# Dispatch, routing and zero store of a three-layer kernel put in another order

## What was changed

- In the narrow path of attention, tiles 0 and 3 of x are transposed after the last scores and tiles 6 and 9 before the last heads; the tiles' order is now 0, 3, 6, 9, 1, 4, ... (`X_ORDER`).
- In the dispatch each engine does the chain's step first: the transposes of the exponentials (dT) come before the last four tiles, `d_tok` is stored before `sum_rep`, the exponentials are read from the bank itself, and the copy of the logits (lT) with its transposes comes last. The products with x wait for the tiles of each of three steps, not for all twelve, and go to bank 6.
- In the routing the one-hot products (`row_hot`, `tile_hot`) come after two of the four split products, not after all four. The first two tiles' combine weights are spread to four groups of rows by products with `ident` (`spread_first`), not by a copy on ScalarE and a transpose.
- The output is zeroed by one store in the second layer, not by two in attention. The first sum waits for it. Units 6 to 8 are loaded under earlier conditions (unit 8 in two halves), for which the bias of two heads and a block of scratch change place in the arena; the second expert's down weights (`down1`) wait for the first two fetches, and the third's (`down2`) goes ahead of `up3`, behind the zero store and the first sum.

```diff
     FIRST = 4
+    DIRECT = 2
     ROW = SLOTS + E
...
     DURING = 4
+    EARLY_HALF = 5
     RING2 = 4
...
     AHEAD_KEY = 1.0e6
+    X_ORDER = [r * TPG + t for t in range(TPG) for r in range(NG)]
     QK_DMAS, V_DMAS = 16 * 4, 16
...
         def halves(n):
-            return 2 if n > 2 * E + RING2 else 1
+            return 2 if n > 2 * E + RING2 or n == EARLY + 2 else 1
         def loaded(n):
...
                 for h in range(halves(n)):
-                    if h:
+                    if h and n == EARLY + 2:
+                        sp.wait_ge(heads_ready, UPB * B)
+                    elif h:
                         sp.wait_ge(unit_loaded[slot_of(n)], loaded(n) - 16)
...
                     load_unit(UNIT_AFTER.index(p))
-                if p in ZERO_AFTER:
-                    sp.wait_ge(zeros_made, 1)
-                    part = ZERO_AFTER.index(p)
-                    first, end = [TT * n // len(ZERO_AFTER) for n in (part, part + 1)]
-                    sp.dma_start(out.rearrange("(n p) d -> p n d", p=P)[:, first:end, :],
-                                 zero_row[:].unsqueeze(1).to_broadcast([P, end - first, DM])).then_inc(rows_zeroed, 16)
                 if p < 0:
...
                                  noise.rearrange("(g p t) e -> p g (t e)", t=TPG, p=P)).then_inc(small_loaded, 16)
-            sp.wait_ge(heads_ready, UPB * B - QB)
             sp.wait_ge(qk_transposed, 3 * NPAIR)
             down1, up2, down2, up3, down3, up4 = range(2 * E + RING2 - 1, 2 * E + RING2 + 5)
-            order = [*range(EARLY, down1), up2, down1, up3, down2, *range(down3, 4 * E)]
-            sums_before = {down3: 1, up4: 3}
+            order = [*range(EARLY, down1), up2, down1, down2, up3, *range(down3, 4 * E)]
+            sums_before = {down2: 1, down3: 2, up4: 3}
             for n in order:
                 m = before_unit(n)
+                if n == EARLY + 1:
+                    sp.wait_ge(logits_ready, 2 * (UPB * B - QB))
                 if n == EARLY + 2:
-                    sp.wait_ge(heads_ready, UPB * B)
+                    sp.wait_ge(heads_ready, UPB * B - QB)
                 if n == EARLY + DURING:
                     sp.wait_ge(part_ready, 1)
-                if n == up3:
-                    sp.wait_ge(c4_ready, 1)
+                if n == down1:
+                    sp.wait_ge(first_arrived[0], 16)
+                    sp.wait_ge(first_arrived[1], 16)
+                if n == down2:
+                    sp.wait_ge(first_arrived[FIRST - 1], 16)
+                    sp.wait_ge(zeros_made, 1)
+                    sp.dma_start(out[0:N].rearrange("(n p) d -> p n d", p=P),
+                                 zero_row[:].unsqueeze(1).to_broadcast([P, TT, DM])).then_inc(rows_zeroed, 16)
                 if n in sums_before:
...
             pool.wait_ge(tables_ready, 1)
-            pool.wait_ge(rows_zeroed, 16 * len(ZERO_AFTER))
             def tile(i, k, j=None):
                 if j is not None:
-                    pool.wait_ge(c4_ready, i + FIRST)
+                    pool.wait_ge(c4_ready, i + (FIRST - DIRECT))
                     turn()
...
                 turn()
+                pool.wait_ge(rows_zeroed, 16)
                 pool.wait_ge(out_added, 16 * i + ZEROED)
...
             act.wait_ge(logitsT_ready, 1)
-            def store_x(t):
-                act.wait_ge(x_ready, t + 1)
-                copy(x_sb[:, t, :], bank[t % 4][:]).then_inc(x_stored_act, 1)
-            for t in range(0, 8, 2):
-                store_x(t)
+            def store_x(n):
+                act.wait_ge(x_ready, n + 1)
+                copy(x_sb[:, X_ORDER[n], :], bank[n % 4][:]).then_inc(x_stored_act, 1)
+            for n in range(0, 6, 2):
+                store_x(n)
             act.wait_ge(col_max_stored, 1)
-            nc.scalar.activation(dT, lT, ACT.Exp, bias=col_neg_max, scale=1.0, accum_out=d_sum).then_inc(dT_stored, 1)
-            for t in range(8, TT, 2):
-                store_x(t)
+            nc.scalar.activation(dT, bank[4][:, 0:TG], ACT.Exp, bias=col_neg_max, scale=1.0, accum_out=d_sum).then_inc(dT_stored, 1)
+            for n in range(6, TT, 2):
+                store_x(n)
             act.wait_ge(part_ready, 1)
-            copy(part, bank[0][:]).then_inc(part_stored, 1)
+            copy(part, bank[6][:]).then_inc(part_stored, 1)
             for e in range(E):
...
                 copy(w_lo[0][:, c, :], REST_BANK[c % 2][:]).then_inc(w_rest_stored, 1)
-            for c in range(REST):
+            for c in range(REST // 2):
                 split_low(c)
             store_g(1)
+            for c in range(REST // 2, REST):
+                split_low(c)
             def place_first(n):
                 act.wait_ge(first_arrived[n], 16)
-                if n:
+                if n > DIRECT:
                     act.wait_ge(c4T_ready, n)
...
                 nc.scalar.activation(hidden_of(hT_hi, half), h_banks[half][:, :, 0:FR], ACT.Relu).then_inc(h_hi_stored[half], 1)
-            for n in range(2):
-                place_first(n)
             for half in range(2):
...
             vec.tensor_copy(col_neg_max, bank[7][:, P:P + 1]).then_inc(col_max_stored, 1)
-            for t in range(5, TT, 2):
-                store_x(t)
-            dve.wait_ge(dT_stored, 1)
-            vec.tensor_copy(sum_rep, d_sum.to_broadcast([P, P]))
+            for n in range(5, 8, 2):
+                store_x(n)
             dve.wait_ge(d_tok_ready, 1)
             vec.tensor_copy(d_tok, bank[6][:, 0:TG]).then_inc(d_tok_stored, 1)
+            dve.wait_ge(dT_stored, 1)
+            vec.tensor_copy(sum_rep, d_sum.to_broadcast([P, P])).then_inc(sum_stored, 1)
+            for n in range(9, TT, 2):
+                store_x(n)
+            vec.tensor_copy(lT, bank[4][:, 0:TG]).then_inc(logitsT_stored, 1)
             dve.wait_ge(part_ready, 1)
...
                 vec.tensor_tensor(row_hot[:, :, own], row_rep[:, :, own], each(row_h[:], P, own), ALU.is_equal).then_inc(hot_ready, 1)
-            for c in range(REST, REST + 2):
-                split_low(0, c)
+            split_low(0, REST)
             dve.wait_ge(slots_routed, 1)
...
             vec.scalar_tensor_tensor(add_i[:], slot_token, -1.0, spare_row, ALU.add, ALU.add).then_inc(tables_ready, 1)
-            for c in range(REST + 2, FC):
+            for c in range(REST + 1, FC):
                 split_low(0, c)
...
                     mm(bank[1][:, 0:P], ident[:], ident[:], start=True, stop=True)
+            def transpose_x(n):
+                if n >= 4:
+                    pe.wait_ge(x_stored_vec if n % 2 else x_stored_act, (n - 4) // 2 + 1)
+                for c in range(DC):
+                    last = transpose(bank[n % 4][:, c * P:(c + 1) * P], xT[:, X_ORDER[n], c, :])
+                last.then_inc(x_ready, 1)
             def transpose_qk(s, j, n, o=bank[0]):
...
                         scores(g)
+                    if g == GROUPS:
+                        pe.wait_ge(qk_stored, 3 * NPAIR)
+                        pe.wait_ge(logits_ready, 2 * UPB * B)
+                        pe.wait_ge(out_bank_free, GROUPS // B + 2)
+                        for n in range(2):
+                            transpose_x(n)
+                    if g == GROUPS + LAG:
+                        pe.wait_ge(out_bank_free, GROUPS - 1 + 2)
+                        for n in range(2, 4):
+                            transpose_x(n)
                     if g >= LAG + 1:
...
                         transpose_qk((p + 1) % 2, gi, n)
-            def transpose_x(t):
-                if t >= 4:
-                    pe.wait_ge(x_stored_vec if t % 2 else x_stored_act, (t - 4) // 2 + 1)
-                for c in range(DC):
-                    last = transpose(bank[t % 4][:, c * P:(c + 1) * P], xT[:, t, c, :])
-                last.then_inc(x_ready, 1)
-            pe.wait_ge(out_bank_free, GROUPS)
-            for t in range(2):
-                transpose_x(t)
             pe.wait_ge(out_bank_free, GROUPS + 2)
...
             last.then_inc(logitsT_ready, 1)
-            for t in range(2, 4):
-                transpose_x(t)
             pe.wait_ge(logits_max_ready, 1)
             transpose(bank[7][0:1, 0:P], col_max).then_inc(group_max_ready, 1)
+            transpose_x(4)
+            pe.wait_ge(max_row_stored, 1)
+            mm(bank[7][:, P:P + 1], max_neg_row[0:1].rearrange("o g s -> o (g s)"), ones[0:1, 0:1],
+               start=True, stop=True).then_inc(col_max_ready, 1)
+            for n in range(5, 8):
+                transpose_x(n)
+            pe.wait_ge(dT_stored, 1)
+            for t in range(TPG):
+                last = transpose(bank[6][:, t * P:(t + 1) * P], dT[:, t * P:(t + 1) * P])
+            last.then_inc(d_tok_ready, 1)
+            for n in range(8, TT):
+                transpose_x(n)
+            pe.wait_ge(d_tok_stored, 1)
+            for t in range(TPG):
+                pe.wait_ge(x_stored_act, 2 * (t + 1))
```

(92 more changed lines are left out.)

## The computation

```python
x = attention(q, k, v)          # 2 x 8 heads x 768 x 64, keys: first 8 and the last 96; x is 1536 x 512
logits = x @ phi                                    # soft layer, 8 experts x 4 slots
d = softmax(logits, axis=0)                         # dispatch, over the tokens
slot_out[e] = relu((d.T @ x)[e] @ w1[e]) @ w2[e]    # 4 rows of each expert
x = softmax(logits, axis=1) @ slot_out              # combine: rank 32
noisy = x @ w_gate + log1p(exp(x @ w_noise)) * noise
top2 = the two largest of each row; weights = softmax over the two
out[row] += weight * relu(x[row] @ w1b[e]) @ w2b[e] # second layer, routed
```

## The kernel as it stood

| | before |
|---|---|
| median of three runs | 392.18 us (390.24 to 393.48) |
| profiled execution, its own time | 387.2 us |
| its span | 385.5 us |
| granted TensorE clock, mean | 0.974 |
| PE busy | 354.3 us, 92% |
| DVE, ACT, POOL busy | 191.8, 168.5, 214.4 us |
| bytes moved | 88.87 MB, mean 231 GB/s |

### Its profile

One profiled execution on the slowest core, in us unless ns is written; L12 is line 12 of the kernel. 1 busy time (PEld: TensorE's weight loads), 2 busy tenths in 40 slices (PEclk: granted clock), 3 DMA queues, 4 the chain that ended last, 5 costly groups with the idle time before them and its releaser, 6 DMA issues.

```text
span 385.5 us, 8691 instructions
## 1 busy us (share of the span) xinstructions
PE 354.3 (92%) x2904; PEld 253.9 (66%) x2904; DVE 191.8 (50%) x640; ACT 168.5 (44%) x437; POOL 214.4 (56%) x422
## 2 busy tenths in 40 slices
PE   7688899999888999878999999999999999999990
PEld 7465677776563444635777777777777777777770
DVE  2899999999462011384362634525426327253210
ACT  3567688887241100151552725425336236353310
POOL 4756777787401050013267758668676676757641
PEclk9999999999997999989899999999999999999996
DMA  9989899999999999995878889859868752423542
GB/s 172 244 232 319 233 235 274 288 300 363 401 399 345 378 398 393 397 404 204 274 200 219 205 253 262 254 141 194 245 142 246 196 115 32 57 32 34 56 48 35
DMA packets 71993, 88.87 MB, mean 231 GB/s; under 512 B 41632, under 2 KB 42128, under 8 KB 71952
## 3 DMA queue, kind: packets, MB, share of 16 engines
q1 hardware_dynamic: 66464, 79.84, 63.4%
q0 software_dynamic: 5200, 8.49, 15.9%
q10 hardware_dynamic: 288, 0.00, 0.0%
HBM read 77.33 MB, written 10.99 MB: 229 GB/s over the span
## 4 chain that ended last, share of the span: by engine, by line
PE 66%; DVE 11%; ACT 10%; issue 9%; DMA 2%; DVEq 1%; POOLq 0%; ACTq 0%
PE y_bank L1619 26%; PE y_bank L1622 13%; ACT arena L803 9%; PE h_banks L1608 5%; PE h_banks L1486 5%; PE y_bank L1523 4%; DVE arena L1070 3%; PE bank L1554 3%; PE bank L1292 3%; DVE arena L954 2%; DVE row_total L1058 2%; PE h_banks L1292 1%; DMA counts_i<-in_n_local 1%; DMA arena<-slot_rows,fetch_i 1%; PE h_banks L1472 1%
## 5 line engine op out<-in xcount | busy, mean ns | idle before, releaser
L1244 DVE SCALAR_TENSOR_TENSOR hT_lo<-h_banks,hT_hi 128x512 fp32r<-128x512 f32 x56 | 38.6, 691 | 110.8 <-ACT hT_hi L886 110.5
L1619 PE MATMUL y_bank<-w_hi,hT_hi 128*128 128x512 f32 x224 | 91.6, 409 | 0.5 <-ACT hT_hi L886 0.5
L1619 PE MATMUL y_bank<-w_lo,hT_hi 128*128 128x512 f32 x224 | 88.5, 395 | 0.0
L886 ACT ACTIVATE hT_hi<-h_banks 128x512 fp32r<-128x512 f32 x56 | 33.4, 599 | 99.0 <-PE y_bank L1622 52.5
L564 POOL TENSOR_TENSOR turn_mark<-turn_mark 128x1 f32<-128x1 f32 x135 | 42.9, 321 | 37.7 <-DMA out_rows<-arena,add_row 15.1
L1622 PE MATMUL y_bank<-w_hi,hT_lo 128*128 128x512 f32 x224 | 60.1, 390 | 0.0
L628 POOL TENSOR_TENSOR arena<-arena,row_inv 128x512 f32<-128x512 f32 (+1 forms) x48 | 46.3, 978 | 23.1 <-DVE row_inv L1062 23.1
L803 ACT ACTIVATE arena<-arena,neg_max 128x256 f32<-128x256 f32 (+1 forms) x96 | 45.9, 479 | 24.1 <-DVE neg_max L1051 24.1
L725 POOL DMA_INDIRECT out_rows<-arena,add_row x28 | 44.8, 1599 | 14.2 <-issue 14.2
L1619 PEld LDWEIGHTS y_bank<-w_hi,hT_hi 128*128 128x128 f32 x224 | 44.1, 197 | 10.8 <-issue 2.7
L1622 PEld LDWEIGHTS y_bank<-w_hi,hT_lo 128*128 128x128 f32 x224 | 42.2, 188 | 9.3
(11 more groups left out here) (200 smaller groups left out, 533.2 us busy)
## 6 DMA issues: line engine op xcount, KB each, us to landing
weight_ring<-in_moe_w SPq DMA_DIRECT2D x15, 2048.0 KB, 12.6
weight_ring<-in_moe_w SPq DMA_DIRECT2D x24, 1024.0 KB, 5.6
arena<-in_moe_w SPq DMA_DIRECT2D x5, 2048.0 KB, 12.2
arena<-in_q SPq DMA_DIRECT2D x16, 192.0 KB, 4.6
arena<-in_k SPq DMA_DIRECT2D x16, 192.0 KB, 5.3
arena<-in_v SPq DMA_DIRECT2D x8, 384.0 KB, 5.0
out_rows<-zero_row SPq DMA_DIRECT2D x2, 1536.0 KB, 10.7
out_rows<-arena,add_row POOLq DMA_INDIRECT x28, 4.9
```

The costliest lines, as they stand in the source:

```text
L1244: vec.scalar_tensor_tensor(hidden_of(hT_lo, half), h_banks[half][:, :, 0:FR], 0.0, hidden_of(hT_hi, half), ALU.max, ALU.subtract).then_inc ...
L1619: mm(y_of(i), hT_hi[:, n, :], w[e % 2][:, n, :], start=(n == 0 and w is w_hi), stop=False)
```

## On the chip

Slower: a run takes 2.0% more time than it did.

The change makes the kernel slower: 399.77 us (median of four runs, 397.34 to 401.21) against 391.21 us before (390.17 to 393.48, four runs), a ratio of 1.0205 with a 95% interval of 1.0126 to 1.0283.

A forecast was written before the change was run, and what follows sets the result against it. It took TensorE, with short steps handing over between engines, as the bound. Dispatch 2.2, routing 0.8 and clock 0.9 us sum to 3.9 us off 392.18, giving 388.3 us, range 385.3 to 391.8.

The forecast's parts named there:

- faster the likelier way: Whole kernel: faster by over 1% given a chance of 0.47, within 1% 0.41, slower 0.12.
- by the rows of its loads it is done before the first sum needs it, so it adds nothing: Second layer: the zero store, moved from attention into the stream of weights, lands before the first sum and costs nothing.
- Dispatch: 2.2 us forecast: Dispatch: two early tiles (1.02 us), logits' transposes (0.61) and PE's idle at d_tok (1.06) leave the path; 2.2 us taken.
- nothing net: Attention's end: two tiles fit a wait, two delay the last heads some 0.5 us, which the logits product gains back.
- Routing: 0.8 us forecast: Routing: fetch starts some 2.6 us earlier, PE finishes reordered work as before, the next transpose follows at once; 0.8 us saved.
- Clock: 0.9 us forecast: First tile: eight products took 3.65 us against 1.85 later; a shorter gap may spare half of the 1.8 us, 0.9.
- Weights have arrived wherever PE asks for them: First product of the dispatch to the last tile: PE never waits for weights, so the chain is nearly all PE work.
- The way to the other side: Second layer: third expert's down weights wait behind zeros and first sum, costing PE some 4 us at two experts; near 397 us; slower 0.12.

## Looking back

### Why the prediction was wrong

The prediction was 388.3 us (385.3 to 391.8), with faster the likelier way; the kernel took 399.77 us, 2.05% slower than before.

**Main cause.** The change holds the queue that loads the weights: until two fetches of combine weights have landed, until the fourth has, for the zero store, and until the first sum has landed (16.6, 7.3 and 15.7 us of waiting). Two units come after 200 us that were there before it. From then on the queue has no lead and so no pauses: 0 us from its release at 200.48 to 270, against 31.6 us between 200 and 270 before. The sums to the output, which run beside the loads, take 8.5 us instead of 5.1. GpSimd waits for each and then places the next combine weights, so its period grows from 6.8 to 9.7 us, more than the 6.4 us that TensorE needs for a tile; TensorE waits 12.3 us for combine weights, and from 220 to 280 us its granted clock is 0.86 to 0.91 in each 20 us, after such gaps, where it was 1.00.

The parts add up. From the second tile's start to the end the two traces lie 20.7 us apart. TensorE's waits from 184 to 300 us are 14.1 us against 0.5, and the lower clock from 220 to 280 us is worth some 6 us (an estimate: the busy time of each 20 us times the share of the clock that is missing).

Evidence, by what each kernel changed: with the tail of the queue (the order and the waits of the loads from the second expert's down weights on) and the zero stores as before, the time is 386.6 us (ratio 0.9974). With that and only the order of the loads changed, 385.2 us. With the waits for the first two sums and the fourth fetch added to that order, 397.1 us. With every wait kept and half the bytes in the late loads, 384.5 us, sums of 5.0 us and pauses again; this kernel reached the tiles and issued its first sum as the slow one did, so neither TensorE's early arrival nor the late first sum is the cause. Put alone into the kernel before, the new tail and the zero store cost 16.6 us (403.5 against 387.0).

Two things are not settled. The wait for two fetches alone gave 386.9 to 397.5 us in four runs. And the loss is not split between the single holds: taking out the zero store alone (398.6 us) or the waits for sums alone (395.7 to 404.8) did not help, as the others still left the queue late.

**The step that failed** is "by the rows of its loads it is done before the first sum needs it, so it adds nothing". The zeros landed at 194.64 us and held the first sum by 2.2 us; but the error was larger. The term for all that the change does to the load queue stood at nothing. I read each load by whether it would land before its reader wanted it, and that nearly held: ScalarE waited 1.7 us in all for down weights (1.2 of them for the second expert's, late by the wait for the fetches, which cost PE 1.8 us up to 190.47 us). What I left out is that a queue which is only just in time has no pauses, and that another engine's transfers live in these pauses. In the traces of before it could be seen: sums that took 4.9 us at the median and up to 7.3, with waits of 1.9 and 2.3 us for them.

**Dispatch: 2.2 us forecast, 1.8 measured.** From the start of the logits product (103.24, then 103.19 us) to the first expert's product it was 15.66 us, then 13.84. The steps were right (two tiles, the logits' transposes and the copy of d_tok off the path), and so was "nothing net" for attention's end.

**Routing: 0.8 us forecast, 0.8 measured.** From the second expert's up product to the first tile's first product it was 13.25 us before and 12.49 after. The forecast was that PE finishes the reordered splits and the warm-up when it did, and that the next step, for which PE had stood idle 0.8 us behind the warm-up, follows at once; both came true (10.13 and 10.14 us to the warm-up's end, then no gap). The fetch of the first tile's combine weights, forecast 2.6 us earlier, was issued 2.2 us earlier against that up product (5.28 us behind it, before 7.48).

**Clock: 0.9 us forecast, and here luck has a part.** The forecast was that a shorter gap ahead of the first tile spares half of the 1.8 us that a low clock had cost there. In the trace the first tile's twelve products took from 179.29 to 182.19 us instead of 184.65 to 189.17, 1.6 us less. Another 2.7 us were gained at a place that I had not counted, between the first expert's product and the second expert's up product of the routing (166.80 us, before 171.40): from 117 to 129 us, behind the dispatch, the granted clock was 1.00 instead of 0.72. But neither gain is shown to come from the change. With only the load queue's tail and the zero store of the change in the kernel before, whose dispatch leaves PE idle just as long (1.05, 0.72 and 0.45 us), both stretches ran at 1.00 as well. And with the new dispatch and routing but the tail and the zero stores as before, the first tile's stretch had a clock of 0.66 (182 to 187 us), as in the kernel before (0.66, 184 to 189). So the gap does not decide it by itself: PE stood idle 0.83, 0.48 and 0.51 us on the way to the first tile in the kernel before and 0.77, 0.48 and 0.51 in the one that ran at 1.00. What does stays open, and the mechanism of the forecast is not shown. The Trainium skill (TensorE: Matmul & The Clock Gate, section What's actually happening) says that the clock is set by how busy the array has been recently. These traces do not show by which stretch: PE was busy 11.32 of the 13 us from 104 to 117 ahead of the 0.72, and 11.40 ahead of the 1.00.

By the second tile the front of the trace was 7.0 us earlier, where 3.9 were forecast, but 4.3 of the 7.0 are this clock, and 2.6 are the steps of the dispatch and the routing. "Weights have arrived wherever PE asks for them" failed by a little: ahead of the tiles PE waited 1.7 us for weights (0.55 at 151.11, 0.24 at 156.24 and 0.93 at 166.80 us), and not at all before. What the front is worth to the whole kernel is measured only with the zero stores in attention: ratios of 0.9974 and 0.9984, the same as the kernel before within noise. No run has the zero store out of attention and the old tail behind it.

**The way to the other side** that I named, some 4 us of TensorE at two experts behind ScalarE's wait for weights, 397 us in all, came near the time by the right beginning (weights behind the zeros and the first sum) and the wrong end: the waits are GpSimd's, at eight tiles. That the number came near is luck.

The Trainium skill states in DMA: Bandwidth & Descriptors, section Issuing engines are not separate DMA queues, that transfers started by the sync and the GpSimd engine run on the same 16 DMA engines and interleave, whoever started them. The traces agree: beside loads without a pause GpSimd's sums took 8.5 us, against 5.1 for the same 128 rows.

### What to carry to other kernels

Before a load is held back so that something small can land first, ask what the queue would have loaded in that time and whether it ever gets the lead back; here the kernels with the waits for fetches and for sums took 397 to 404 us at the median, and those without them, or with late loads of half the bytes, 385 to 387. Judge a load queue by its pauses as well as by its deadlines: add up what it waits for besides its own loads, and look at the landing times of the other engines' transfers in the same stretch. And where an engine waits for its own last transfer before it serves the others, its period is that landing time plus its steps; compare it with the bottleneck's period before moving traffic there. And before a gain is put down to a smaller gap and a better clock, look at the same stretch in a kernel that has the old gap: here it ran at full clock too.

### What the runs showed of the hardware

- One sum of 128 rows to memory (L738, 28 of them) took 4.7 us from issue to landing at the least, 9.2 us at the most in the kernel after; with loads of half the bytes beside it, no more than 5.8 us. The time of a load tells less: 1 MB took 6.3 us (median) in the kernel after and 5.5 in the one before, but 5.6 in a slow kernel whose sums took 8.5, and 6.1 in one that was as fast as before, with sums of 5.1.
- The mean rate hardly tells the two apart. From 200 to 250 us it was 234 GB/s before and 240 after, while the median sum took 5.5 and 8.5 us.
- The zero store, 3 MB, took 10.3 us from issue to landing in the tiles' stage, begun while a load of 2 MB was under way. In attention, in the kernel before, its two halves took 8.2 and 13.2 us. Of the kernels with the new dispatch and routing, the five with the zero stores and the old places of the loads in attention had the first tile's first product at 181.82 to 183.39 us, the three without at 179.29 to 179.53.
- Two kernels with the same dispatch and the same idle times of PE in it had different clocks behind it: 0.72 from 117 to 129 us in the kernel before, 1.00 in the one with only the queue's tail and the zero store changed (and with it the place of one early load).
